# Attention before two MLP layers: another order of the software pipeline's steps, PV in smaller pieces

### What does this kernel compute?

```python
scores = (1 / sqrt(64)) * q @ k.T
thresh = max(scores, -1) - tau
attn = exp(where(scores >= thresh, scores, -1e9) - max)
attn = attn / (sum(attn) + 1e-9)
x = attn @ v                         # heads side by side: (2304, 512)
h = x @ w_in1;  x = (s * relu(h)**2 + b) @ w_out1
h = x @ w_in2;  y = (max(h, 0) + alpha * min(h, 0)) @ w_out2
```

### Which lines change?

`LAYOUT` sets Q, L and K at positions 2, 5 and 8 (before: Q 0, K 5, L 6). Nearly all transposes come one step later or at another step, and the PV pieces stand at nine steps instead of four. The copy of the second output group follows one step earlier. In ScalarE's step the copy of turned tiles moves ahead of the last tile's copy, of the q/k high part and of the output copy. `turned` is indexed flat, which leaves its addresses as they were.

```diff
-        LAYOUT = ["Q", 0, 1, 2, 3, "K", "L", 4, 5, 6, 7, 8]
+        LAYOUT = [0, 1, "Q", 2, 3, "L", 4, 5, "K", 6, 7, 8]
...
-        TURNS = [(5, 0, False), (6, 1, False), (7, 2, False), (8, 3, False), (9, 0, True),
-                 (10, 4, False), (12, 5, False), (13, 6, False), (14, 7, False), (15, 4, True)]
+        TURNS = [(6, 0, False), (7, 1, False), (8, 2, False), (9, 3, False), (10, 0, True),
+                 (11, 4, False), (12, 5, False), (14, 6, False), (15, 7, False), (16, 4, True)]
...
-        PV = {12: [(0, 0), (0, 1)], 14: [(0, 2), (0, 3), (0, 4)], 19: [(1, 0), (1, 1), (1, 2)],
-              21: [(1, 3), (1, 4)]}
+        PV = {10: [(0, 0)], 11: [(0, 1)], 13: [(0, 2)], 14: [(0, 3)], 15: [(0, 4)],
+              18: [(1, 0), (1, 1)], 19: [(1, 2)], 20: [(1, 3)], 21: [(1, 4)]}
...
-        FIRST_OUT, SECOND_OUT = 15, 22
+        FIRST_OUT, SECOND_OUT = 15, 21
...
                 if after.tile:
                     exp(after)
+                for turn in turns_at(n0, l):
+                    copy_turned(turn)
                 if later.turns_last:
                     copy_last(later)
+                if later.prepares:
+                    qk_high(later)
                 for group, at in ((0, FIRST_OUT), (1, SECOND_OUT)):
                     out_of = Use(n0, l - at)
                     if out_of.pos == 0 and out_of.inside:
                         o_copy(out_of.pair, group)
-                if later.prepares:
-                    qk_high(later)
-                for turn in turns_at(n0, l):
-                    copy_turned(turn)
```

More of the change, by code:

```diff
@@ L131, in attention_mlp_mlp @@
         wide = [psum[:, 2 * i:2 * i + 2, :] for i in range(WIDE)]
-        turned = psum[:, 6, :].rearrange("p (c q) -> p c q", q=P)
+        turned = psum[:, 6, :]
         o_bank = psum[:, 7, :]
@@ L562, in copy_turned @@
                     dst = pt[:, :, QT - 1, t.q0:t.q0 + 2 * P].rearrange("p h (j q) -> p h j q", q=P)
-                    src = turned.rearrange("p (j h) q -> p h j q", h=2)
+                    src = turned.rearrange("p (j h q) -> p h j q", h=2, q=P)
                     nc.scalar.copy(dst, src).then_inc(turned_out, 1)
                 else:
-                    nc.scalar.copy(pt[:, t.head, 0:QT - 1, t.q0:t.q0 + P], turned).then_inc(turned_out, 1)
+                    nc.scalar.copy(pt[:, t.head, 0:QT - 1, t.q0:t.q0 + P],
+                                   turned.rearrange("p (c q) -> p c q", q=P)).then_inc(turned_out, 1)
             def copy_last(t):
@@ L896, in turn @@
                     for n in range(4):
-                        mm = nc.tensor.transpose(turned[:, n, :], ex[:, t.i + n, S - P:S], ident[:])
+                        mm = nc.tensor.transpose(turned[:, n * P:(n + 1) * P], ex[:, t.i + n, S - P:S], ident[:])
                 else:
                     for c in range(QT - 1):
-                        mm = nc.tensor.transpose(turned[:, c, :], ex[:, t.i, c * P:(c + 1) * P], ident[:])
+                        mm = nc.tensor.transpose(turned[:, c * P:(c + 1) * P], ex[:, t.i, c * P:(c + 1) * P], ident[:])
                 mm.then_inc(turned_in, 1)
```

### Where does the old version spend its time?

One profiled execution on the slowest core, in us unless ns is written; L12 is line 12 of the kernel. 1 busy time (PEld: TensorE's weight loads), 2 busy tenths in 40 slices (PEclk: granted clock), 3 DMA queues, 4 the chain that ended last, 5 costly groups with the idle time before them and its releaser, 6 DMA issues.

```text
span 1130.9 us, 19159 instructions
## 1 busy us (share of the span) xinstructions
PE 1102.4 (97%) x5881; PEld 888.6 (79%) x5881; DVE 524.1 (46%) x1008; ACT 518.0 (46%) x925; POOL 263.9 (23%) x440
## 2 busy tenths in 40 slices
PE   6899999999999999999999999899999999999998
PEld 5677777777668888888888889788888888888887
DVE  6778888878833342242233236622332332232232
ACT  4677777777754432232232226633333333333343
POOL 2555565656554400000000007800000000000000
PEclk9999999999999999999999999999999999999999
DMA  6666565655311100000000004400000000000010
GB/s 154 149 165 145 135 150 129 151 131 128 92 34 52 47 19 0 0 0 0 0 0 0 0 0 131 131 1 1 27 11 0 0 37 0 0 37 0 0 39 19
DMA packets 100118, 59.75 MB, mean 53 GB/s; under 512 B 67040, under 2 KB 83440, under 8 KB 100080
## 3 DMA queue, kind: packets, MB, share of 16 engines
q1 hardware_dynamic: 100080, 59.28, 20.8%
HBM read 30.94 MB, written 4.72 MB: 32 GB/s over the span
## 4 chain that ended last, share of the span: by engine, by line
PE 89%; ACT 3%; POOL 3%; SPq 2%; issue 1%; DVE 1%; DMA 0%; ACTq 0%; DVEq 0%
PE psum L822 23%; PE psum L821 23%; PE psum L823 23%; PE psum L927 8%; PE psum L900 6%; PE psum L843 2%; ACT pt L566 2%; PE psum L845 2%; PE psum L829 2%; PE psum L897 1%; POOL wout_lo L471 1%; POOL win_lo L468 1%; SPq L366 1%; PE psum L908 1%; SPq L342 1%
## 5 line engine op out<-in xcount | busy, mean ns | idle before, releaser
L821 PE MATMUL psum<-x_hi,win_hi 128*128 128x512 f32 (+1 forms) x640 | 238.9, 373 | 1.4 <-DVE x_lo L752 1.4
L822 PE MATMUL psum<-x_lo,win_hi 128*128 128x512 f32 (+1 forms) x640 | 238.4, 373 | 0.0
L823 PE MATMUL psum<-x_hi,win_lo 128*128 128x512 f32 (+1 forms) x640 | 238.4, 372 | 0.0
L821 PEld LDWEIGHTS psum<-x_hi,win_hi 128*128 128x128 f32 x640 | 120.5, 188 | 25.2 <-DVE x_lo L752 2.5
L822 PEld LDWEIGHTS psum<-x_lo,win_hi 128*128 128x128 f32 x640 | 120.6, 188 | 23.0
L823 PEld LDWEIGHTS psum<-x_hi,win_lo 128*128 128x128 f32 x640 | 120.3, 188 | 23.2
L770 DVE SCALAR_TENSOR_TENSOR act_r<-act_n,nalpha,act_r 128x512 f32<-128x512 f32 (+1 forms) x80 | 55.8, 698 | 158.9 <-ACT act_r L624 158.6
L695 DVE TENSOR_REDUCE negm<-psum 128x1 f32<-128x576 f32 x144 | 108.0, 750 | 44.6 <-PE psum L845 41.5
L491 POOL TENSOR_SCALAR ex<-ex,none_in,rinv 128x576 f32<-128x576 f32 x144 | 118.8, 827 | 24.9 <-DVE rinv L714 23.2
L762 DVE SCALAR_TENSOR_TENSOR g_lo<-act_r,b_c,g_hi 128x512 fp32r<-128x512 f32 (+1 forms) x80 | 60.6, 758 | 134.3 <-ACT g_hi L616 134.3
L616 ACT ACTIVATE g_hi<-act_r,b_c 128x512 fp32r<-128x512 f32 (+1 forms) x80 | 54.6, 682 | 147.4 <-PE psum L823 124.8
(11 more groups left out here) (80 smaller groups left out, 1627.6 us busy)
## 6 DMA issues: line engine op xcount, KB each, us to landing
k_twice<-k_hi SPq DMA_DIRECT2D x64, 144.0 KB, 2.5
stage<-in_moe_w_out_dram SPq DMA_DIRECT2D x32, 256.0 KB, 2.7
k_low_half<-k_lo SPq DMA_DIRECT2D x32, 144.0 KB, 2.5
out_dram<-stage SPq DMA_DIRECT2D x18, 256.0 KB, 2.2
raw_q<-in_q_dram SPq DMA_DIRECT2D x32, 128.0 KB, 2.4
raw_k<-in_k_dram SPq DMA_DIRECT2D x32, 128.0 KB, 2.5
raw_v<-in_v_dram SPq DMA_DIRECT2D x32, 128.0 KB, 2.6
q_both<-q_hi SPq DMA_DIRECT2D x32, 128.0 KB, 2.3
```

The source lines that it names most:

```text
L821: nc.tensor.matmul(dst, lhs[0], rhs[0], start=first, stop=False)
L822: nc.tensor.matmul(dst, lhs[0], rhs[1], start=False, stop=False)
L823: return nc.tensor.matmul(dst, lhs[1], rhs[0], start=False, stop=final)
```

### How long did it take before?

| | |
|---|---|
| median of 3 runs | 1134.03 us (1132.73 to 1134.11) |
| the profiled execution | 1132.73 us, span 1130.9 us |
| TensorE busy | 1102.4 us, 97% |
| VectorE, ScalarE, GpSimd busy | 46%, 46%, 23% |
| 60 to 270 us: longest waits, in us | VectorE's maximum for scores 26.5; ScalarE's copy of turned tiles for TensorE 21.9; TensorE's weight loads for that copy 12.8 |
| 150 to 180 us, of 30 us | TensorE 29.11, VectorE 24.33, ScalarE 22.85, GpSimd 16.14 |
| k_low_half from k_lo by DMA | 32 issues, 144 KB each, 2.5 us to landing |

### What did the forecast say?

TensorE was taken to bound the attention stage, with waits for ScalarE's copy. Waits back -1.3, switches +0.35 and stall +0.4 make -0.55 us a pair, times 15 is -8 us: 1126 us, from 1112 to 1140.

### Did it help?

The edit cost 1.5% of the run time.

The kernel got slower: 1133.47 us before, about 1150 us after (median of three executions 1150.4 us, 1147.16 to 1152.53), a ratio of 1.0146 with a 95% interval of 1.0115 to 1.0178. One further execution of the changed kernel took 3449 us; it is left out of the comparison. Lines behind 567 are numbered one higher than before (PV is L928, the turned tiles L898 and L901, the scores L844 and L846).

A forecast was written before the change was run, and what follows sets the result against it.

The forecast's parts named there:

- What bounds a pair: Attention stage, 18.6 us a pair: TensorE nearly always the last link, some 1.8 us through ScalarE's copy of turned tiles.
- The waits come back: Attention stage: PV in nine pieces covers most of ScalarE's copies of turned tiles, 1.3 of 1.8 us a pair back.
- Five more switches cost 0.35 us a pair: TensorE in attention: five more switches between PV and other matmuls, an estimated 0.05 to 0.1 us each.
- The short way from K to the next pair's tile 0: K's transposes to next scores: about 7.5 us of TensorE work against 8 us or more for data, stall about 0.4 us.
- the strongest way to a slower kernel: Before tile 0: k_hi waits a whole step more behind exp, stall grows to 1.5 us a pair, kernel about 1142 us.
- The branch with no stall: Before the next pair's first scores: stall hidden and VectorE, 81% busy, keeps up; kernel takes 1113 us.

### Why was the prediction wrong?

**Direction and size.** The prediction was 1126 us, from 1112 to 1140, with a chance of 0.26 for slower. Measured was about 1150 us, slower by 17 us.

**The main cause of the outcome.** Cutting PV into nine pieces bought 1.5 us a pair of waits for about 1.75 us of switches between PV and other matmuls, so the expected gain was paid back in full. On top of that came a stall of 0.53 us a pair, since K is transposed too late for the next pair's first scores; with K two positions earlier the changed kernel took 1139.4 us instead of about 1150 us, with pairs 0.60 us shorter.

**What bounds a pair: right.** TensorE was the last link in nearly all of the chain, with ScalarE's copy of the transposed tiles the one wait worth removing. With K moved two positions earlier, the changed kernel kept TensorE busy for all 210 of 210 us at 18.87 us a pair, and no row of its waits shows TensorE held by another engine. Five switches fewer, at 0.35 us each, make 17.1 us of own work in the kernel before, so its 18.6 us held 1.5 us of waits. The rows of the waits before say the same: TensorE's weight loads and matmuls waited 12.8 + 1.2 + 2.5 = 16.5 us for ScalarE's copies in 11.3 pairs. The prediction had 1.8 us.

**The waits come back: right, and a little low.** It expected 1.3 us a pair; the whole 1.5 us came back, as no weight load of the transposes waits for the copy any more (12.8 us of such waits from 60 to 270 us before). The pieces do this only together with ScalarE's new order: nine pieces with the old order took 1160.1 us in the old layout and 1162.9 us in the new one. In both of these kernels the last piece of an output group stands in the step of its output copy, and that copy ahead of the copy of turned tiles.

**Five more switches cost 0.35 us a pair: this is the step that failed.** They cost 0.35 us each, about 1.75 us a pair, five times the term. Each time TensorE goes from 128-column matmuls to PV's 64-column ones and back, the start of PV is 0.17 us late, its own way out is 0.15 us longer than its streaming, and the first score matmul behind it takes 0.03 us more. With PV's weights widened to 128 columns the fixed cost was 0.00 us, so the width is the cause, not the type of the operands or the bank. The Trainium skill says in "TensorEngine Tiling (Array Packing)", Key Properties, that changing the tiling mode drains TensorE; it gives no time for it. The traces fit that: a piece of four matmuls with 320 columns streams in 0.54 us at 64 columns and in 1.08 us at 128, as if the two heads' matmuls ran side by side, and going in and out costs 0.35 us. No row shows the drain itself. The number stood in the profile of the kernel before: lumps of 12 and 8 matmuls took 1.77 and 1.23 us there, which leaves 0.15 us when the streaming of 0.54 us a piece is taken off, and transposes that had been held were followed by scores after 0.41 us but by PV after no less than 0.58 us. The prediction's 0.05 to 0.1 us was a guess from no row.

**The short way from K to the next pair's tile 0: right, and a little low.** Tile 0 is the pair's first tile of scores; it needs the high and low parts of k, which DMAs stack in the form that it reads. The prediction had the stall at 0.4 us a pair and named its growth to 1.5 us as the strongest way to a slower kernel. It set 7.5 us of TensorE's work against 8 us or more for the data. The data need 8.65 us from K's transposes to tile 0 (2.76 us until ScalarE has the high part, then the issue of six DMAs and the landing), and TensorE's work in between was 8.1 us; both are about 0.6 us longer than the prediction had them, so that the difference, a standstill of 0.53 us, came out near by some luck. ScalarE had two exps and a copy ahead of the high part, not one and a copy.

**The branch with no stall.** The prediction gave 1113 us for a hidden stall. Its own terms make -1.3 + 0.35 = -0.95 us a pair, 1120 us; 1113 us needs the whole 1.8 us of waits back.

**The sum with measured terms.** -1.5 (waits) + 1.75 (switches) + 0.53 (stacked k too late) = +0.8 us a pair, and the pair went from 18.63 to 19.47 us, +0.84. Tile 0 of the second pair starts at 31.5 us before and 31.6 us after, and that of the last pair at 292.8 and 306.6 us, 13.8 us later; 14 pairs at 0.84 us are 11.8 us of them. Another 1.4 us are added behind the last pair's tile 0, presumably by the switches of the last PV pieces. The second pair alone takes 2.1 us more, 1.3 us above the usual, and the clock has a part in that:

```profile
30.00:45.00 15.00, 13.03 (x88) 10.48 (x90) 10.69 (x26) 9.10 (x17) 7.89 (x16) 0.89 0.58 139
...
30.00:45.00 15.00, 13.43 (x80) 9.95 (x81) 8.77 (x24) 7.61 (x15) 5.82 (x12) 0.77 0.60 143
```

The first row is of the kernel before, the second of the kernel after; the third number from the end is the mean granted clock, 0.89 and 0.77. With full speed (2.4 GHz) and half of it (1.2 GHz) as the two levels, (1 - 0.77) / 0.5 x 15 = 6.9 us were at the lower one against 3.3 us. TensorE had been busy for 9.8 us of the 15 us ahead of it, against 12.2 us before. By estimate the longer half-speed stretch costs at most 3.6 / 2 = 1.8 us. How much of this each part of the change brings was not isolated.

**What stays open.** Without the stall, nine pieces and four lumps took the same (1139.4 and 1139.9 us), and both stayed above the kernel before, by 6.5 and 7 us. For the nine pieces layer 1 starts 5.9 us later than before: 1.1 us of these come in the second pair, 3.7 us in the 13 pairs after it (0.24 us each from 60 to 270 us, switches less waits), 1.1 us after the last pair's tile 0. With four lumps the switches are as few as before, yet TensorE waits 1.7 us a pair for ScalarE's copies, so the layout has a price too: with Q, L and K at the new positions, four lumps, no stall and ScalarE's old order the kernel took 1147.8 us, 14 us more than before. Which position or transpose step costs this was not tried. With four lumps, undoing the stall gave 5.6 us and not 11, since waits for the copy took its place.

### What carries over to other kernels?

Before narrow matmuls are spread between wide ones to fill gaps, take the price of a switch from the trace: compare lumps of different length, and the start-to-start time into the narrow ones with that into wide ones. Here it was 0.35 us, nearly as much as the 0.43 us of work in a piece of 256 columns. And when producer steps are moved in a software pipeline, lay the whole chain from producer to consumer (here 8.65 us with its DMAs) against the work left between them; moving K's transposes two steps earlier was worth 11 us.

### What did the runs show that was not expected?

The wait that the profile put down to VectorE's mask was a DMA's: the mask ended 0.06 to 0.10 us before the pair's first scores by chance, while these started 3.23 to 3.27 us after the issue of the first DMA of k's low half, and 3.22 to 3.29 us after it with PV back in four lumps, where the mask ended 2 us earlier.

The same reordering of ScalarE's step (the copy of turned tiles first) cost 9 us in the kernel before and gave 12 us in the changed one: it delays k's high part, and it frees the transposes from an output copy that waits for TensorE in the same step.

Parts that undo a loss don't add: four lumps gave 5 us and K two positions earlier 11 us alone, 10 us together. Where two waits take turns on the path, removing one shows only what the other leaves.
